# Issuing layer 2's sums first in each TensorE iteration of a fused attention and two-layer MLP kernel

### What does this kernel compute?

```python
w = exp(weight_gen - max); w = w / (sum(w) + 1e-9)        # 7 taps, 8 heads
x = einsum('bshk,bskhg->bshg', w, x_unf)                  # 8192 tokens x 192
# layer 1: w_in 192x2048, w_out 2048x192
h = x @ w_in
P = a[0] + a[1]*h + a[2]*h*h + a[3]*h*h*h
Q = 1.0 + abs(b[0])*abs(h) + abs(b[1])*h*h
x = (P / (Q + 1e-6)) @ w_out
# layer 2: own w_in, w_out
h = x @ w_in
y = (h * clip(h + 3.0, 0.0, 6.0) / 6.0) @ w_out
```

### What does the change do?

From the iteration after `ALONE` (21) on, counted over the whole kernel, TensorE issues `layer2_out(c)` ahead of the two products instead of behind them. `layer1_out` stays last. The condition also holds for the last iterations, where layer 1 has ended and `layer1_in` and `layer1_out` do nothing. No other engine's instructions change.

```diff
                 for c in range(NC):
-                    layer1_in(c)
-                    layer2_in(c)
-                    layer2_out(c)
+                    if (s + 1) * NC + c <= ALONE:
+                        layer1_in(c)
+                        layer2_in(c)
+                        layer2_out(c)
+                    else:
+                        layer2_out(c)
+                        layer1_in(c)
+                        layer2_in(c)
                     keep_busy(BUSY.get((s + 1) * NC + c, 0))
                     layer1_out_plain(c)
                     layer1_out(c)
```

### Where does the old version spend its time?

The page is one execution under the profiler, slowest core; times in us unless marked ns, Lnnn a source line. Parts: engine busy times, 40 slices in busy tenths (PEclk is TensorE's granted clock), DMA queues, the critical chain, the costliest instruction groups (busy, mean ns, idle before and its releaser), DMA issues.

```text
span 1231.3 us, 19174 instructions
## 1 busy us (share of the span) xinstructions
PE 1203.3 (98%) x5179; PEld 964.7 (78%) x5179; DVE 1166.1 (95%) x1876; ACT 1162.0 (94%) x2180; POOL 1122.7 (91%) x883
## 2 busy tenths in 40 slices
PE   6888999999999999999999999999999999999998
PEld 4335888888888888888888888888888888888876
DVE  8999999999999999999999999999999999999933
ACT  6889999999999999999999999999999999999954
POOL 6989999999999999999999999999999999966664
PEclk9998999999999999999999999999999999999999
DMA  8862331333333133222412332231333221010000
GB/s 204 180 137 63 70 76 39 67 68 76 73 66 69 36 72 80 61 61 65 91 38 57 74 88 60 51 79 44 68 73 74 61 56 40 14 22 23 5 22 18
DMA packets 64693, 80.65 MB, mean 66 GB/s; under 512 B 15816, under 2 KB 42184, under 8 KB 64328
## 3 DMA queue, kind: packets, MB, share of 16 engines
q1 hardware_dynamic: 63384, 77.46, 27.2%
q0 software_dynamic: 1200, 1.97, 1.4%
HBM read 57.49 MB, written 9.98 MB: 55 GB/s over the span
## 4 chain that ended last, share of the span: by engine, by line
PE 90%; DVE 5%; issue 2%; POOL 1%; ACT 1%; DMA 0%; DVEq 0%; POOLq 0%; ACTq 0%
PE h L753 9%; PE acc L770 9%; PE h L754 9%; PE h L755 9%; PE h L756 9%; PE acc L767 9%; PE acc L764 9%; PE h L757 9%; PE acc L760 9%; PE acc L761 9%; DVE early L1257 1%; DVE q_recip L1265 1%; DVE early L1251 1%; DVE early L1284 1%; POOL mix L642 1%
## 5 line engine op out<-in xcount | busy, mean ns | idle before, releaser
L681 POOL TENSOR_TENSOR g_lo<-late,g_hi 128x512 fp32r<-128x512 f32 x255 | 343.8, 1348 | 58.5 <-ACT g_hi L1037 40.1
L671 POOL TENSOR_TENSOR g_lo<-early,g_hi 128x512 fp32r<-128x512 f32 x240 | 324.4, 1352 | 0.0
L1292 DVE SCALAR_TENSOR_TENSOR late<-late,h 128x512 f32<-128x512 f32 x256 | 176.5, 690 | 42.6 <-ACT late L1025 41.1
L753 PE MATMUL h<-x_hi,w_in_hi 128*128 128x512 f32 x511 | 202.8, 397 | 7.7 <-DVE early L1284 4.2
L754 PE MATMUL h<-x_lo,w_in_hi 128*128 128x512 f32 x511 | 199.8, 391 | 0.0
L755 PE MATMUL h<-x_hi,w_in_lo 128*128 128x512 f32 x511 | 199.7, 391 | 0.0
L756 PE MATMUL h<-x_tail_hi,w_in_tail 128*128 128x512 f32 x511 | 199.7, 391 | 0.0
L757 PE MATMUL h<-x_tail_lo,w_in_tail 128*128 128x512 f32 x511 | 199.2, 390 | 0.0
L770 PE MATMUL acc<-g_lo,w_out 128*128 128x512 f32 x496 | 193.4, 390 | 1.1 <-POOL g_lo L671 1.1
L760 PE MATMUL acc<-g_hi,w_out 128*128 128x512 f32 x496 | 193.2, 390 | 0.7 <-ACT g_hi L1014 0.6
L1274 DVE SCALAR_TENSOR_TENSOR h<-early,coef,h 128x512 f32<-128x512 f32 x256 | 193.7, 757 | 0.0
(11 more groups left out here) (113 smaller groups left out, 2424.1 us busy)
## 6 DMA issues: line engine op xcount, KB each, us to landing
mix_w<-mix_weights SPq DMA_DIRECT2D x75, 192.0 KB
mix_w<-mix_weights SPq DMA_DIRECT2D x75, 144.0 KB
x_win<-in_x SPq DMA_DIRECT2D x15, 393.0 KB, 3.2
mix_w<-mix_weights SPq DMA_DIRECT2D x60, 96.0 KB
mix_w<-mix_weights SPq DMA_DIRECT2D x60, 72.0 KB
out_y<-late SPq DMA_DIRECT2D x16, 256.0 KB, 2.0
late<-late SPq DMA_DIRECT2D x31, 128.0 KB, 2.3
x_tail_hi<-tail_hi SPq DMA_DIRECT2D x60, 64.0 KB, 2.0
```

The source lines that it names most:

```text
L671: nc.gpsimd.tensor_tensor(g1_lo[p][:, :], neg_g[p], g1_hi[p][:, :].bitcast(F32), ALU.subtract).then_inc(g1_lo_ready, 1)
L681: nc.gpsimd.tensor_tensor(g2_lo[p][:, :], gate[p], g2_hi[p][:, :].bitcast(F32), ALU.subtract).then_inc(g2_lo_ready, 1)
L753: pe.matmul(out[:, :], w_hi[:, cols], hi[:, :], start=True, stop=False)
```

### What were the times without the change?

| what | value |
|---|---|
| time, median of 3 runs | 1232.88 us (1232.07 to 1233.23) |
| the profiled execution: its own time | 1233.07 us |
| the profiled execution: its span | 1231.3 us |
| TensorE (PE), matmuls | 1203.3 us busy, 98%, 5179 instructions |
| VectorE (DVE) | 1166.1 us busy, 95% |
| ScalarE (ACT) | 1162.0 us busy, 94% |
| GpSimd (POOL) | 1122.7 us busy, 91% |
| the chain that ended last | PE 90%, DVE 5%, issue 2% |

### What happened to the run time?

The kernel now needs 5.2% more time.

| | before | after |
|---|---|---|
| time, median | 1232.47 us (4 runs) | 1297.34 us (4 runs) |
| ratio | | 1.0524, 95% interval 1.0511 to 1.0537 |
| span of the profiled execution | 1231.3 us | 1295.6 us |
| PE busy | 1203.3 us, 98% | 1220.1 us, 94% |
| DVE, ACT, POOL busy | 1166.1, 1162.0, 1122.7 us | 1177.7, 1180.6, 1122.6 us |

The kernel became 64.9 us slower. The forecast was 1246 us with a range to 1262: the direction was right, the size five times too small.

The account below looks back on a forecast made before the run. TensorE was taken to bound the kernel between 300 and 1180 us. Loaded stretch 7 us, tail iterations 4.8 us and last product 1.1 us summed to 13 us over 1232.9, or 1246 us; range 1234 to 1262 us.

Parts of the forecast that it names:

- All it can win back is idle time of TensorE, and almost none is left.: Between 300 and 1180 us TensorE never stands idle; the change removes no work, so there is almost nothing to win.
- the list of what the earlier sums wait for: Layer 2's sums start 2.26 us earlier in each iteration; the only wait named for them was L767's for GpSimd's low part.
- I estimate 0.5 us in each of 14 blocks, 7 us: Loaded stretch: loss from L767 stalling for GpSimd's low part and later work shifting, 0.5 us a block, 7 us in all.
- the 1.4 us that the forecast called the most for one block: Loaded stretch: a stall of about 0.3 us plus a shift of up to 1.13 us from the later products.
- a low part with 2.0 us to spare: Loaded stretch, kernel before: GpSimd's low part ends at 603.98 us, its matmul L767 starts at 605.98.
- The forecast's own sum: Loaded stretch: L767 moves from 605.98 to 603.71 us, before the low part ends at 603.98: stall of about 0.3 us.
- the 1.13 us: Both products end 5 matmuls later; what follows on ScalarE and VectorE, and GpSimd's input, can shift by as much.
- 2.5 us an iteration instead of 2.26: Tail: two iterations become 3.4 us plus 1.6 us for seven matmuls; over some 20 iterations 4.8 us lost.
- 1.1 us for the last product: End of the kernel: the last product ends 1.1 us later, and the closing chain with it.
- 5.9 us in the tail: Tail: the 4.8 us from longer iterations and the 1.1 us from the later last product, taken together.
- The chain of 3.4 us: Tail, layer 2 alone: from the end of the product (1196.39) to the end of the low part (1199.77).
- The way to the other side: GpSimd frees buffers earlier, meets every deadline, tail's chain hidden: 1233 or 1231 us; chances within 0.2% 0.14, faster 0.08.

### Why was the prediction right in direction and wrong in size?

The main cause of the outcome: two results that TensorE needs for layer 2's sums had less to spare than the new order takes away. ScalarE's copy, which empties the accumulators once a block, ended 1.0 to 1.7 us ahead of its reader, and GpSimd's low part 0.7 to 0.9 us at its tightest in most blocks; the new order asks for both 2.26 us earlier, while what ScalarE and GpSimd work on comes up to 1.13 us later. The kernel went from 1232.5 to 1297.3 us. With the sums on the low part put back behind the products, and the old order kept in the one iteration of each block that starts new sums, it took 1234.45 us: these two waits are 62.9 of the 64.9 us. Apart, the old order in that one iteration won 26.7 us, and the low part's sums put back won 40.5 us.

- **"All it can win back is idle time of TensorE, and almost none is left."** Right: nothing was won. With both waits taken away, three of the five matmuls of layer 2's sums still came first, and 1.8 us of loss remained.
- **The step that failed first: the list of what the earlier sums wait for.** The forecast took only the low part. The sums also reuse their accumulators, and once in every block they must wait until ScalarE has copied the old ones out. Before, that copy ended 1.0 to 1.7 us ahead of its reader (in one block 627.02 against 628.13 us); this could have been read beforehand. After, it is 1.8 to 1.9 us late in 15 blocks, 29 us of gaps. With the copy moved forward in ScalarE's list, and nothing else, the kernel took 1270.8 us; with the old order in that one iteration 1270.6 us.
- **"I estimate 0.5 us in each of 14 blocks, 7 us", for the low part while both layers run.** Mechanism right, size four times too small: 28.6 us of gaps, 2.0 us a block, above even the 1.4 us that the forecast called the most for one block. The margin was read in the wrong iteration. The forecast took a low part with 2.0 us to spare; nine chunks earlier in the same block of the kernel before there is one that ends at 564.32 us and is read at 565.13, with 0.8 us to spare. The forecast's own sum, made with this margin, gives a stall of 1.45 us, and up to 2.6 with the 1.13 us; the 2.0 us measured lie between. That is a check of size and not a proof, since the stalls do not fall on that chunk: a block has up to four of them (0.2, 0.9, 0.5 and 1.2 us in one), at its 6th, 12th, 15th and 16th low part. Each earlier stall moves the later deadlines. Why they fall there was not settled. That they also hold back GpSimd's own input, and so keep it late, is not shown: with the copy's wait taken away its waits ahead of the low part fell from 75.2 to 54.6 us in this stretch, and the low part's gaps stayed (28.6 and 29.2 us). With 9 us a block less for GpSimd to do, these gaps fell only by half, to 14.4 us; most of the rest comes from other instructions ahead of the low part in GpSimd's list.
- **"2.5 us an iteration instead of 2.26" and 1.1 us for the last product, 5.9 us in the tail.** With the change in the tail alone the kernel lost 9.0 us. The chain of 3.4 us was right; the stretch from the low part's first matmul to the end of the product was 1.88 us and not 1.6, since after a wait the next matmul follows at 0.33 us, not 0.2265, and the last one takes 0.39 us to end. That makes 2.65 us an iteration. Another 1.9 us are the same forgotten copy, of which the kernel before had already paid 0.25. From the start of the last product's last matmul to the start of the last store it took 5.40 us in both kernels (1223.20 to 1228.60 us and 1287.51 to 1292.91), so the later last product did cost its 1.1 us in full.
- **The way to the other side**, that GpSimd runs ahead since its buffers come free earlier: the freed buffers were real (17.7 us of waits for them went to none while both layers run), but all of these waits lay after 880 us. Before that GpSimd had had no such wait, so buffers that came free earlier could give it nothing there.

### What carries over to other kernels?

When an instruction is moved forward on a saturated engine, list everything its semaphores wait for, also those that are waited for only once in a block, such as an accumulator that has to be emptied, and read for each the margin between its end and its reader. Read it in every iteration of a block and not in one: here the margins of one and the same pair ran from 0.8 to 5.1 us within a block, and the forecast stood on one of 2.0. If one part of a group waits and another does not, split the group: the three matmuls on the high part could come first for 1.8 us, the two on the low part could not.

### What did the runs show of the hardware that was not expected?

A wait costs TensorE more than the idle time that the profile shows. The 15 waits for the copy show as 25.1 us of idle time in the changed kernel, but the starts lie 29 us further apart, as a matmul's row of 0.39 us covers part of the gap behind it, and the matmul after the waiting one came at 0.31 to 0.34 us in place of 0.2265 (655.27 to 655.58 us behind the copy).
